# The first two products of a gated layer by one level of Strassen's algorithm, in two groups of 768 tokens, on one Trainium2 core

### What does this kernel compute?

```python
def _moe2_setup():
    n_tokens, d_model, d_ff = (1536, 512, 1536)
...
def _moe2_ref(x, w_a, w_b, w_out) -> np.ndarray:
    a = x @ w_a
    b = x @ w_b
    return (a * b @ w_out).astype(np.float32)
...
def reference(**kwargs):
    attn_out = _attn_ref(**attn_kwargs)
    B, H, S, D = attn_out.shape
    x = np.ascontiguousarray(attn_out.transpose(0, 2, 1, 3)).reshape(B * S, H * D)
    x = _moe_ref(x=x, **moe_kwargs)
    return _moe2_ref(x=x, **moe2_kwargs)
```

### What was edited?

Layer two is done in two groups of 768 tokens with 6 steps each, 12 steps in all; a step makes 256 hidden columns. In a step the weights (512 x 256) and the tokens (512 x 768) are cut into 2 x 2 blocks, and a and b are made by the Winograd form of Strassen's algorithm: 7 block products in place of 8, each of 2 blocks of 128 in the inner dimension by 3 matmuls, with 384 columns. So a is 42 matmuls of 384 columns and b 42 more. Operands are 7 combinations of blocks each (3 or 4 of them sums), split into high and low after the sums; the results of a step are put together from the products by DVE in SBUF (u2, u4), with one product copied by ACT. The token operands are made once for each group, the weight operands anew in each of the 12 steps: DVE adds, ACT rounds, POOL subtracts, and each kind of weight has one buffer (another one for the last step). POOL now makes the low parts of a*b too. The output of a step is 6 tiles of 6 matmuls of 512 columns in four banks, and DVE scales each tile by the token's gate and adds it to rows in SBUF (out_acc). The program on the host lays w_a and w_b out in the order of the blocks.

```diff
     HELD = 2 * C1
     ROW = DM + 2
-    FB = FF // P
+    STEPS = FF // (2 * P)
+    UNITS = 2 * STEPS
+    XN = T * P // 4
...
+
+        A22, A11, A12, S1, S2, S3, S4 = range(7)
+        B11, B21, B22, T1, T2, T3, T4 = range(7)
+
...
+
+        AB_BLOCKS = ((1, 1), (0, 0), (0, 1), (1, 0))
+        AB_READY = (4, 5, 7, 9)
+
+        def out_bank(n, i):
+            return bank[:, (0 if n == UNITS - 2 else 4) + i % 4, :]
+
...
+            def load_weights(kind, n):
+                m = chunk_no[kind, n]
+                if m < 3:
+                    sp.wait_ge(s_cv, EXPERT_CHUNKS - STAGES + m + 1)
+                elif m < 5:
+                    sp.wait_ge(s_wl0, m - 2)
+                else:
+                    sp.wait_ge(s_wl, m - 4)
+                    sp.wait_ge(s_sum, len([k for k, at in chunk_no.items() if at <= m - 3 and k[0] != "o"]))
+                src = {"a": w_a, "b": w_b, "o": wo_v}[kind][n % STEPS]
+                sp.dma_start(raw_chunk(m).rearrange("p (i n) -> p i n", i=2) if kind == "o" else raw_chunk(m), src).then_inc(s_st[m % 3], 16)
+
+            load_weights("a", 0)
...
+            def weight_low(kind, n):
+                m = chunk_no[kind, n]
+                ops = weight_ops(kind, n)
+                pool.wait_ge(s_wh, m - 1)
+                if kind == "o":
+                    raw = raw_chunk(m).rearrange("p (i n) -> p i n", i=2)
+                    pool.tensor_tensor(ops[:, 1], raw, ops[:, 0].bitcast(F32), ALU.subtract).then_inc(s_wl, 1)
+                    return
+                raw = raw_chunk(m)[:, 256:CH].rearrange("p (o k c) -> p o k c", o=3, k=2)
+                pool.tensor_tensor(ops[:, 1, 0:3], raw, ops[:, 0, 0:3].bitcast(F32), ALU.subtract).then_inc(s_wl, 1)
+                pool.wait_ge(s_sh, sums_no(kind, n) - 1)
+                sums = weight_sums(kind).rearrange("p (o k c) -> p o k c", o=4, k=2)
+                pool.tensor_tensor(ops[:, 1, 3:7], sums, ops[:, 0, 3:7].bitcast(F32), ALU.subtract).then_inc(s_sl, 1)
+
+            def ab_low(n):
+                for e in range(4):
+                    i, half = AB_BLOCKS[e]
+                    pool.wait_ge(s_ch, 4 * n + e + 1)
+                    ab = ab_of(n)
+                    pool.tensor_tensor(ab[:, 1, i, half], ab_raw[:, e], ab[:, 0, i, half].bitcast(F32), ALU.subtract).then_inc(s_cl, 1)
+
...
+            weight_low("o", 0)
+            for n in range(UNITS):
+                ab_low(n)
+                if n == 3:
+                    x_low(B22, 1, 1, 3)
+                    x_low(B21, 1, 0, 2)
+                if n + 1 < UNITS:
+                    weight_low("b", n + 1)
+                if n + 2 < UNITS:
+                    weight_low("a", n + 2)
+                if n in (0, 1):
+                    gather_y(8 + 2 * n)
+                    gather_y(9 + 2 * n)
+                if n == 2:
+                    save_rows(10)
+                    save_rows(11)
+                    gather_gates(1)
+                if n == 4:
+                    x_low(T2, 1, 1, 6)
+                    x_low(T4, 1, 0, 7)
+                if n == STEPS - 1:
+                    for t in range(6):
+                        scatter_out(t)
+                if n + 1 < UNITS:
+                    weight_low("o", n + 1)
             pool.drain()
-            for t in range(8, T):
+            for t in range(6, T):
...
+            def weight_high(kind, n):
+                m = chunk_no[kind, n]
+                ops = weight_ops(kind, n)
+                chunk_landed(act, m)
+                if n == UNITS - 1 and kind != "a":
+                    act.wait_ge(s_B, 7 * STEPS)
+                elif kind == "o":
+                    if n >= 1:
+                        act.wait_ge(s_ot, 6 * n)
+                    else:
+                        act.wait_ge(s_yps, TILES + 1)
+                else:
+                    act.wait_ge(s_A if kind == "a" else s_B, 7 * n)
+                if kind == "o":
+                    act.activation(ops[:, 0], raw_chunk(m).rearrange("p (i n) -> p i n", i=2), ACT.Copy).then_inc(s_wh, 1)
+                    return
+                raw = raw_chunk(m)[:, 256:CH].rearrange("p (o k c) -> p o k c", o=3, k=2)
+                act.activation(ops[:, 0, 0:3], raw, ACT.Copy).then_inc(s_wh, 1)
+                act.wait_ge(s_sum, sums_no(kind, n) + 1)
+                sums = weight_sums(kind).rearrange("p (o k c) -> p o k c", o=4, k=2)
+                act.activation(ops[:, 0, 3:7], sums, ACT.Copy).then_inc(s_sh, 1)
+
...
+            for n in range(UNITS):
+                copy_m1("b", n)
+                if n < UNITS - 1:
+                    weight_high("o", n)
+                ab_high(n, 0)
+                ab_high(n, 1)
+                ab_high(n, 2)
+                if n + 1 < UNITS:
+                    copy_m1("a", n + 1)
+                ab_high(n, 3)
+                if n == 4:
+                    x_high(T2, 1, 1, 3)
+                if n + 1 < UNITS:
+                    copy_a11(n + 1)
+                    weight_high("b", n + 1)
+                if n + 2 < UNITS:
+                    weight_high("a", n + 2)
+                if n < 3:
...
+            def add_weights(kind, n):
+                m = chunk_no[kind, n]
+                raw, sums = raw_chunk(m), weight_sums(kind)
+                a21, a22, a11, a12 = (raw[:, i * 256:i * 256 + 256] for i in range(4))
+                s1, s2, s3, s4 = (sums[:, i * 256:i * 256 + 256] for i in range(4))
+                chunk_landed(dve, m)
+                if n >= 2:
+                    dve.wait_ge(s_sl, sums_no(kind, n - 1) - 1)
+                link(dve.tensor_tensor(s1, a21, a22, ALU.add))
+                link(dve.tensor_tensor(s2, s1, a11, ALU.subtract))
+                dve.tensor_tensor(s4, a12, s2, ALU.subtract)
+                dve.tensor_tensor(s3, a11, a21, ALU.subtract).then_inc(s_sum, 1)
...
+            def add_out(n, i):
...
+                if n % STEPS == 0:
...
+                    dve.tensor_scalar(out_acc[:, i], out_bank(n, i), gate2[:, t:t + 1], None, ALU.mult).then_inc(s_o, 1)
+                else:
+                    dve.wait_ge(s_o, 6 * n - 6 + i + 1)
+                    dve.scalar_tensor_tensor(out_acc[:, i], out_bank(n, i), gate2[:, t:t + 1], out_acc[:, i],
...
+            def make_a(n):
+                sum_u2("a", n)
+                sum_u4("a", n)
+                dve.wait_ge(s_A, 7 * n + 4)
+                dve.wait_ge(s_a, 5 * n + 2)
+                dve.tensor_tensor(a_sb[:, 0], part(A_BANKS[3]), u4_sb[:, :], ALU.add).then_inc(s_a, 1)
+                if 1 <= n:
+                    add_weights("b", n)
+                dve.wait_ge(s_A, 7 * n + 6)
+                dve.tensor_tensor(a_sb[:, 2], part(A_BANKS[2]), u2_sb[:, :], ALU.add).then_inc(s_a, 1)
+                dve.wait_ge(s_A, 7 * n + 7)
+                dve.tensor_tensor(a_sb[:, 3], part(A_BANKS[3]), u2_sb[:, :], ALU.add).then_inc(s_a, 1)
+                if n + 1 < UNITS:
+                    add_weights("a", n + 1)
+
+            def make_b(n):
+                sum_u2("b", n)
+                sum_u4("b", n)
+                if n == 0:
+                    y_landed(dve, TILES)
+                else:
+                    dve.wait_ge(s_cl, 4 * n)
+                dve.wait_ge(s_B, 7 * n + 4)
+                dve.wait_ge(s_b, 9 * n + 2)
+                dve.tensor_tensor(ab_raw[:, 0], part(B_BANKS[3]), u4_sb[:, :], ALU.add).then_inc(s_b, 1)
+                dve.wait_ge(s_b, 9 * n + 3)
+                dve.wait_ge(s_a, 5 * n + 5)
+                dve.tensor_tensor(ab_raw[:, 0], ab_raw[:, 0], a_sb[:, 0], ALU.mult).then_inc(s_b, 1)
+                dve.wait_ge(s_B, 7 * n + 5)
+                dve.wait_ge(s_a11, n + 1)
+                dve.tensor_tensor(ab_raw[:, 1], part(B_BANKS[0]), a_sb[:, 1], ALU.mult).then_inc(s_b, 1)
+                dve.wait_ge(s_B, 7 * n + 6)
+                dve.tensor_tensor(ab_raw[:, 2], part(B_BANKS[2]), u2_sb[:, :], ALU.add).then_inc(s_b, 1)
+                dve.wait_ge(s_b, 9 * n + 6)
+                dve.tensor_tensor(ab_raw[:, 2], ab_raw[:, 2], a_sb[:, 2], ALU.mult).then_inc(s_b, 1)
+                dve.wait_ge(s_B, 7 * n + 7)
+                dve.tensor_tensor(ab_raw[:, 3], part(B_BANKS[3]), u2_sb[:, :], ALU.add).then_inc(s_b, 1)
+                dve.wait_ge(s_b, 9 * n + 8)
+                dve.tensor_tensor(ab_raw[:, 3], ab_raw[:, 3], a_sb[:, 3], ALU.mult).then_inc(s_b, 1)
+
...
+            make_b(0)
+            for n in range(1, UNITS):
+                make_a(n)
+                if n < UNITS - 1:
+                    for i in range(6):
+                        add_out(n - 1, i)
+                        second_x(n - 1, i)
+                make_b(n)
+            for n in (UNITS - 2, UNITS - 1):
+                for i in range(6):
+                    add_out(n, i)
...
-            for u in range(UNITS - 1):
-                dve.wait_ge(s_B, u + 1)
-                dve.wait_ge(s_a, u + 1)
-                if u >= 1:
-                    dve.wait_ge(s_cl, u)
```

(126 more changed lines are left out.)

521 lines of the change are left out of this document (271 added, 250 removed).

### Where does the old version spend its time?

The page is one execution under the profiler, slowest core; times in us unless marked ns, Lnnn a source line. Parts: engine busy times, 40 slices in busy tenths (PEclk is TensorE's granted clock), DMA queues, the critical chain, the costliest instruction groups (busy, mean ns, idle before and its releaser), DMA issues.

```text
span 802.8 us, 13176 instructions
## 1 busy us (share of the span) xinstructions
PE 793.5 (99%) x4412; PEld 674.5 (84%) x4413; DVE 458.2 (57%) x716; ACT 362.8 (45%) x740; POOL 364.8 (45%) x311
## 2 busy tenths in 40 slices
PE   8999999999999999999999999999999999999997
PEld 5899999999997788888888888888888888888886
DVE  5988988988997989999866004532212122121211
ACT  7877877877886343434343543111212111121112
POOL 6798898898891355455454534000411002010001
PEclk9999999999999999999999999999999999999999
DMA  7473453453332577877767304300101000010001
GB/s 199 119 192 96 126 166 95 133 157 98 100 101 74 191 243 213 252 243 248 240 198 236 101 28 115 109 0 14 40 1 53 1 14 13 1 53 0 1 1 52
DMA packets 48666, 86.62 MB, mean 108 GB/s; under 512 B 17857, under 2 KB 19905, under 8 KB 48625
## 3 DMA queue, kind: packets, MB, share of 16 engines
q1 hardware_dynamic: 41888, 69.36, 29.9%
q0 software_dynamic: 3856, 11.33, 4.9%
q10 hardware_dynamic: 2880, 5.39, 1.8%
HBM read 73.29 MB, written 11.30 MB: 105 GB/s over the span
## 4 chain that ended last, share of the span: by engine, by line
PE 79%; issue 16%; DVE 2%; POOL 1%; DMA 1%; ACT 0%; POOLq 0%; DVEq 0%
PE bank L1754 9%; PE bank L1684 9%; PE bank L1473 8%; PE bank L1653 7%; PE bank L1651 7%; PE bank L1652 7%; PE bank L1691 4%; PE bank L1758 4%; PE bank L1436 4%; PE bank L1457 4%; PE bank L1490 4%; PE bank L1492 3%; PE bank L1514 2%; PE bank L1698 2%; PE bank L1396 2%
## 5 line engine op out<-in xcount | busy, mean ns | idle before, releaser
L1360 DVE TENSOR_TENSOR ab_raw<-bank,a_sb 128x512 f32<-128x512 f32 x35 | 24.2, 691 | 183.9 <-PE bank L1653 183.9
L409 DVE CAST w_split<-stage 128x1024 fp32r<-128x1024 f32 x68 | 69.9, 1029 | 68.2 <-PE bank L1691 52.7
L1096 DVE TENSOR_TENSOR pT_lo<-bank,pT_hi 128x384 fp32r<-128x384 f32 x192 | 99.7, 550 | 9.4 <-ACT pT_hi L846 9.0
L846 ACT ACTIVATE pT_hi<-bank 128x384 fp32r<-128x384 f32 x192 | 87.7, 491 | 36.1 <-PE bank L1473 33.3
L1128 DVE TENSOR_REDUCE neg_max<-bank 128x1 f32<-128x768 f32 x96 | 91.4, 953 | 17.6 <-PE bank L1457 17.0
L413 DVE TENSOR_TENSOR w_split<-stage,w_split 128x1024 fp32r<-128x1024 f32 x72 | 99.3, 1383 | 2.3
L1473 PE MATMUL bank<-ident,probs 128*128 128x128 f32 x576 | 94.2, 277 | 0.3 <-DVE pT_lo L1096 0.3
L717 POOL TENSOR_TENSOR hT_lo<-hT_raw,hT_hi 128x512 fp32r<-128x512 f32 x38 | 54.5, 1435 | 78.1 <-ACT hT_raw L921 77.9
L866 ACT ACTIVATE probs<-bank,neg_max 128x768 f32<-128x768 f32 x96 | 86.8, 904 | 5.9 <-DVE neg_max L1128 5.1
L981 ACT ACTIVATE a_sb<-bank 128x512 f32<-128x512 f32 x35 | 20.9, 597 | 131.9 <-PE bank L1653 131.9
L1473 PEld LDWEIGHTS bank<-ident,probs 128*128 128x128 f32 x576 | 74.8, 151 | 6.2 <-issue 0.8
(11 more groups left out here) (269 smaller groups left out, 1768.1 us busy)
## 6 DMA issues: line engine op xcount, KB each, us to landing
stage<-w SPq DMA_DIRECT2D x64, 512.0 KB, 4.5
q_raw<-qT SPq DMA_DIRECT2D x32, 192.0 KB, 3.7
k_raw<-kT SPq DMA_DIRECT2D x32, 192.0 KB, 3.9
sorted_y<-y_sb ACTq DMA_DIRECT2D x19, 257.0 KB, 5.2
q_pair<-qT SPq DMA_DIRECT2D x8, 384.0 KB, 4.3
v_raw<-v_keys SPq DMA_DIRECT2D x16, 192.0 KB, 4.0
stage<-w_a SPq DMA_DIRECT2D x6, 512.0 KB, 4.8
stage<-w_b SPq DMA_DIRECT2D x6, 512.0 KB, 4.5
```

The costliest lines, as they stand in the source:

```text
L846: act.activation(pT_hi[:, half, part * GT:(part + 1) * GT, j * P:(j + 1) * P], pT_ps[part].rearrange("p (k q) -> p k q", q=P), ACT.Copy).t ...
L1096: dve.tensor_tensor(pT_lo[dst], pT_ps[part].rearrange("p (k q) -> p k q", q=P), pT_hi[dst].bitcast(F32), ALU.subtract).then_inc(s_pl, 1)
```

### How fast was the old version?

| what | value |
|---|---|
| median of 3 runs (lowest to highest) | 804.66 us (804.34 to 805.74) |
| span of the profiled execution | 802.8 us |
| PE busy, instructions | 793.5 us (99%), 4412 |
| DVE busy | 458.2 us (57%) |
| ACT busy | 362.8 us (45%) |
| POOL busy | 364.8 us (45%) |
| granted TensorE clock | 1.00 in every stretch from 380 to 780 us |

### What happened to the run time?

New time over old: 1.023, so slower.

The changed kernel took 823.2 us (median of 4, 822.25 to 825.03), the kernel before 804.68 us beside it: 1.023 times the time before, 95% interval 1.0216 to 1.0245. The profiled execution has a span of 820.4 us, against 802.8 us before.

A forecast was written before the change was run, and what follows sets the result against it. The prediction took TensorE to bound layer two: 804.7 us less 20.5 us for shorter a and b matmuls, plus 8 us for late GpSimd work, gave about 792 us, with a range of 786 to 802 us.

The forecast's parts named there:

- The saving on TensorE: Layer two, a and b: 1008 matmuls of 384 columns replace 864 of 512, 175 us for 196, about 20.5 us less.
- what the change adds lies mostly beside the path: Each layer-two step: VectorE's about 15 to 17 us and GpSimd's 17 us should fit beside TensorE's 22.8 us.
- Three places where GpSimd comes late: Last step's b weights (about 3 us), step 2's gate gathers (1 to 2), scatters between steps 5 and 6 (about 3): 8 us.
- The rival: VectorE and GpSimd slow each other in SBUF; 12 steps each wait 2 us: about 816 us; chance of slower 0.06.
- GpSimd's chain would no longer fit: In layer two's steps, GpSimd's subtractions, slowed by VectorE's SBUF work, would exceed 22.8 us; part of the 816 us case.
- The 0.55 us by which VectorE's additions were priced: In each layer-two step, about 14 VectorE adds of 384 columns were put at 0.55 us each.
- uneven length: The weight subtraction's 1.383 us in the earlier profile was taken as a mean over single operations of differing length.

### Why was the prediction wrong?

The forecast was 792 us, 12.7 us faster; the change is 18.5 us slower. The main cause: VectorE's operations with both inputs in SBUF stand still while GpSimd's subtractions run, and TensorE waits for what stands behind them in VectorE's program. With the weight sums reading one operand from PSUM from step 1 on (ScalarE makes the copies, and the only other edit is the waits that guard them) the same kernel took 793.98 us in place of 823.2 us.

- The saving on TensorE, 84 matmuls of 384 columns at 0.174 us in a step and so 20.5 us less on its path, was right. The 42 matmuls of a, undisturbed, took 7.28 us, and a step of the steady part that doesn't wait takes 22.79 us, against a forecast of 22.8. With the waits taken away nearly all of it is there: with the sums and multiplications reading one operand from PSUM, the gathers and scatters spread and two token operations moved, the kernel took 786.01 us, 18.4 us under the kernel before, with 1.2 us of idle TensorE in layer two.
- The step that failed is that what the change adds lies mostly beside the path, as VectorE has about 15 to 17 us and GpSimd 17 us of work in a step of 22.8. Each was priced by itself, and what they cost each other was put at nothing in the sum. In layer two of the changed kernel GpSimd is busy for 215.5 of 319 us, and a sum of 256 columns, 0.41 us alone, took 2.32 and 1.94 us in the mean at two places of each step, a multiplication of 384 columns up to 5.43 us in place of 0.56. In the steady steps the two sums ended 0.3 us after GpSimd's operation did. VectorE's busy time in layer two was 249 us; in the kernel of 786.01 us it is 184 us.
- Three places where GpSimd comes late, 8 us together, was the whole loss in the forecast; 38 us were lost. From the start of layer two's matmuls (501.5 us) to the end (815.9 us) there are 314 us, against 276 us of TensorE's own work (175 for a and b, 98 for the output, 3 for transposes). By steps (from one a to the next, over 22.8 us and the transposes): 1.6 and 2.6 in steps 0 and 1, 1.0 in each of 2 and 3, 10.1 in step 4, 3.9 in step 5, 7.2 in step 7, 1.8 in each of steps 6, 8, 9 and 10, and 4.2 in the last. The places themselves were well chosen: with only the weight sums freed, the steps in which the gathers, the scatters and the last b weights tell (4, 7 and the last) lost 1.6, 2.1 and 2.7 us, 6.4 together. The gathers and scatters cost by way of VectorE: behind them GpSimd subtracted without a pause just when a multiplication needed SBUF twice (5.39 us in step 4, 5.43 us in step 7). Spreading them alone gave only 2.8 us back (820.43 us), as sums and a token operation were then held.
- The rival, that the two engines slow each other down and each of the 12 steps waits 2 us, about 816 us, had the right mechanism and was given 6 in 100. It was still 7 us too low. The steady steps wait 1.8 us, near its figure, but steps 4 and 7 lose four to six times as much. It also said that GpSimd's chain would no longer fit. That isn't what happened in the steady steps: with the order of VectorE's sums changed and all of GpSimd's work left, they took 22.79 us, and that kernel took 811.98 us.
- Not in the forecast at all: after the longer waits TensorE runs at half the granted clock for a while. In step 4 the a products took 11.3 us in place of 7.3: 2.4 us of waiting and 1.6 us at 0.32 us for a matmul in place of 0.174 us. Four such stretches, at a granted clock of 0.56 to 0.57 (from 601, 615, 696 and 792 us), hold about 6 of the 38 us, by the distances between starts.

The trace of the kernel before held the sign. The 0.55 us by which VectorE's additions were priced is the mean of an operation that reads one operand from PSUM; it took 545 to 559 ns in all 192 cases, though GpSimd was busy for 202 of the 232 us in which they lie (19.8 to 251.7 us). The weight subtraction, which reads SBUF twice, took 1.23 us in the median and up to 2.35 us, and the forecast passed over this as uneven length. One of the long ones, and what GpSimd did (timelines of DVE and POOL, kernel before):

```profile
399.67 2.19 DVE L413 TENSOR_TENSOR w_split<-stage,w_split 128x1024 fp32r<-128x1024 f32 x1
```

```profile
399.33 1.45 POOL L717 TENSOR_TENSOR hT_lo<-hT_raw,hT_hi 128x512 fp32r<-128x512 f32 x1 [3.98 <-ACT hT_raw L921]
```

What order alone could give was tried three times: 811.98, 813.91 and 811.57 us, none under 804.4. Taking the second SBUF input away from the sums gave 793.98 us at once, from three of the multiplications alone 817.76 us; there the sums were held as before, one of them for 7.58 us in step 4. With sums and multiplications freed together and the order changed it was 793.35 us, since one subtraction of 768 columns on the second group's tokens, still with both inputs in SBUF, took 6.35 us; with it moved to a place where GpSimd pauses, 786.01 us.

The shared access is what the Trainium skill states in "SBUF — State Buffer", section "SBUF: two separate sides": GpSimd and those VectorE operations that have two SBUF inputs (or run in a two-port mode) take one pair of ports, whichever starts first holds it for its whole instruction, and the other waits. The traces here agree for two SBUF inputs: 2324 ns against 421 ns for the same sum with one input in PSUM, under the same GpSimd work. No run here tests the two-port mode. The trace of the kernel before has a case beside it: a cast of 1024 columns from SBUF to SBUF, 0.69 us otherwise, took 1.78 us when it began at 394.12 us, during a GpSimd subtraction that ended at 395.35 us. So two SBUF inputs aren't the only way to be held.

What stays open: what decides whether a held operation gets in after one GpSimd operation or only after several, and how much a kernel with the same waits but the full clock would take, as the half clock's share was read from starts and not tested by a run.

### What carries over to other kernels?

Work that moves onto VectorE and GpSimd at once must not be summed engine by engine: list VectorE's operations whose two tensor inputs both lie in SBUF, and price each at its own time plus the rest of a GpSimd operation (here 0.4 us became 2 to 2.5 us, and 4 to 7.6 us where GpSimd subtracted without a pause). Casts from SBUF to SBUF belong on the list (1.78 us in place of 0.69 in the kernel before). Such operations could here read one operand from PSUM, by a copy on an engine with time left (ScalarE went from 50% to 54% busy) or by writing an intermediate back into its bank. Put the rest where GpSimd is idle, and not in front of the operation that frees a bank for TensorE. Count an idle TensorE at more than its idle time where it comes back at half the clock, as it did here after 2.25 us without work.

### What did the runs show of the hardware?

- A series of GpSimd operations can hold a VectorE operation longer than one of them: 5.39, 6.35 and 7.58 us for operations that take 0.56, 0.95 and 0.41 us, while GpSimd had several subtractions in a row. At other times VectorE got in after one. What decides this the runs don't show.
- GpSimd's indirect DMA instructions differ from its subtractions in this, but not in a way that the runs settle: a multiplication with both inputs in SBUF begun at 592.64 us, during a gather's instruction, took its usual 0.56 us, and one begun at 676.72 us, during a scatter's, took 5.43 us, through the two groups of subtractions behind it.
- VectorE's additions to the output rows, which read a tensor and a per-partition factor from SBUF and a tensor from PSUM, were not held: 0.74 us in the mean in the changed kernel, 0.75 us in the kernel of 786.01 us.
- VectorE wrote a sum of 384 columns back into the PSUM bank it read from in 0.56 us, against 0.55 us into SBUF, and multiplied from there in 0.557 us.
- The rate of matmuls with 384 columns in layer two, 0.174 us, is that of the attention part. With 0.120 us for 256 columns and 0.227 us for 512 in the kernel before, the three sizes lie on one line: 0.418 us for 1000 columns and 0.013 us for each matmul. So a cut into shorter matmuls cost only the latter, though each loads its weights anew (0.19 us, behind the matmul before).
